# Seven block products for the last 768 tokens of the first MLP

**Profiler page.** One profiled execution on the slowest core, in us unless ns is written; L12 is line 12 of the kernel. 1 busy time (PEld: TensorE's weight loads), 2 busy tenths in 40 slices (PEclk: granted clock), 3 DMA queues, 4 the chain that ended last, 5 costly groups with the idle time before them and its releaser, 6 DMA issues.

```text
span 864.8 us, 15369 instructions
## 1 busy us (share of the span) xinstructions
PE 851.4 (98%) x5961; PEld 792.3 (92%) x5961; DVE 500.5 (58%) x822; ACT 405.7 (47%) x981; POOL 190.0 (22%) x231
## 2 busy tenths in 40 slices
PE   8999999999999999999999999999999999999998
PEld 6899999999989999999999889988989889898986
DVE  6754555545544542343336676678675778676663
ACT  6653454344433532232224565466564565555552
POOL 6789233443324426441000000000000000000000
PEclk9999999999999999999999999999999999999999
DMA  9972269536953544651267594434564434544301
GB/s 313 354 190 89 80 212 230 139 98 219 221 159 99 166 122 152 213 189 61 86 240 259 149 321 127 122 111 121 159 222 119 120 114 121 161 145 122 110 1 73
DMA packets 85304, 136.37 MB, mean 158 GB/s; under 512 B 6000, under 2 KB 38896, under 8 KB 85232
## 3 DMA queue, kind: packets, MB, share of 16 engines
q1 hardware_dynamic: 82496, 126.21, 45.8%
q0 software_dynamic: 2736, 9.18, 5.7%
HBM read 102.86 MB, written 32.51 MB: 157 GB/s over the span
## 4 chain that ended last, share of the span: by engine, by line
PE 91%; DMA 3%; DVE 2%; ACT 2%; POOL 1%; issue 1%; SPq 0%; DVEq 0%; ACTq 0%; POOLq 0%
PE ps L822 22%; PE ps L726 21%; PE ps L755 21%; PE ps L794 20%; DMA vd<-v_in 2%; PE ps L677 1%; PE ps L658 1%; PE ps L635 1%; PE ps L607 1%; ACT ps L904 1%; PE ps L650 1%; PE ps L662 1%; DMA vb<-vx_in 1%; DMA qkd<-qkf_in 0%; PE ps L629 0%
## 5 line engine op out<-in xcount | busy, mean ns | idle before, releaser
L794 PE MATMUL ps<-x7h,wr 128*128 128x384 f32 x672 | 145.5, 338 | 3.4 <-DVE hid L1263 1.6
L794 PEld LDWEIGHTS ps<-x7h,wr 128*128 128x128 f32 x672 | 121.0, 188 | 19.7 <-DVE hid L1263 2.7
L726 PE MATMUL ps<-xh,wi_hi 128*128 128x384 f32 x384 | 131.3, 342 | 0.6 <-issue 0.2
L755 PE MATMUL ps<-gh,wo_hi 128*128 128x384 f32 x384 | 130.6, 340 | 0.0
L755 PE MATMUL ps<-gl,wo_hi 128*128 128x384 f32 x384 | 128.6, 335 | 0.0
L726 PE MATMUL ps<-xh,wi_lo 128*128 128x384 f32 x384 | 128.5, 335 | 0.0
L726 PE MATMUL ps<-xl,wi_hi 128*128 128x384 f32 x384 | 128.5, 335 | 0.0
L755 PE MATMUL ps<-gh,wo_lo 128*128 128x384 f32 x384 | 128.4, 334 | 0.0
L1248 DVE TENSOR_TENSOR ps<-ps,fn 128x384 f32<-128x384 f32 x96 | 54.2, 565 | 126.5 <-ACT fn L937 126.3
L822 PE MATMUL ps<-w_hi,g2l 128*128 128x512 f32 x288 | 114.1, 396 | 0.0
L822 PE MATMUL ps<-w_lo,g2h 128*128 128x512 f32 x288 | 113.7, 395 | 0.0
(11 more groups left out here) (139 smaller groups left out, 1367.0 us busy)
## 6 DMA issues: line engine op xcount, KB each, us to landing
wr<-w_seven SPq DMA_DIRECT2D x168, 256.0 KB, 2.7
w_seven<-prep SPq DMA_DIRECT2D x32, 448.0 KB, 4.2
qk<-qkx_in SPq DMA_DIRECT2D x20, 512.0 KB, 5.5
w_split<-prep_out SPq DMA_DIRECT2D x16, 512.0 KB, 3.9
qkd<-qkf_in POOLq DMA_DIRECT2D x9, 640.0 KB, 8.0
vb<-vx_in SPq DMA_DIRECT2D x20, 256.0 KB, 4.7
y_between<-stage SPq DMA_DIRECT2D x6, 768.0 KB, 4.7
xr<-y_between SPq DMA_DIRECT2D x6, 768.0 KB, 6.2
```

The costliest lines, as they stand in the source:

```text
L726: mm = MM(ps[:, h_bank(s), 0:NT], w, xx[:, kc, :], start=(n == 0), stop=(n == last))
L755: mm = MM(ps[:, j, 0:NT], w[:, c % 4, cols], gg[:, :], start=(first and n == 0), stop=(last and n == 2))
L794: mm = MM(ps[:, bank, 0:NT], weights[:, hl, kc, :].bitcast(F32R), xx[:, kc, :], start=(i in (0, 1, 3) and n == 0), stop=(n == 3 * HALF - 1 ...
```

**Timings so far.**

| | before |
|---|---|
| device time, median of 3 | 868.48 us (867.03 to 868.67) |
| profiled execution, time | 866.56 us |
| profiled execution, span | 864.8 us |
| granted TensorE clock | full in all 40 slices |
| busy: PE, DVE, ACT, POOL | 851.4, 500.5, 405.7, 190.0 us |
| share of PE in the chain that ended last | 91% |
| first MLP's last contraction and first block product | about 475 us |
| last preparation of weights' sums on GpSimd (POOL) | starts at 327.1 us |

**Task.**

```python
def _attn_ref(q, k, v):                      # q, k, v: (4, 8, 576, 64) f32
    ...                                      # Sd = 144: q, k, v averaged over groups of 4 positions
    out_up = np.repeat(sm_attn(q_d, k_d, v_d), 4, axis=2)
    mask = np.abs(pos[:, None] - pos[None, :]) < 4
    ...
    return (out_up + np.matmul(softmax(where(mask, scores, -1e6)), v))

def _moe_ref(x, w_in, w_out):                # x (2304, 512), w_in (512, 2048), w_out (2048, 512)
    h = x @ w_in
    g = h - np.tanh(h)
    return (g @ w_out).astype(np.float32)

def _moe2_ref(x, w_in, w_out):               # same shapes
    h = x @ w_in
    g = h * np.cos(h)
    return (g @ w_out).astype(np.float32)

def reference(**kwargs):
    attn_out = _attn_ref(**attn_kwargs)
    x = attn_out.transpose(0, 2, 1, 3).reshape(B * S, H * D)
    x = _moe_ref(x=x, **moe_kwargs)
    return _moe2_ref(x=x, **moe2_kwargs)
```

**Change tried.** The first MLP's tiles 4 and 5 are replaced by one turn of eight windows, built as in the second MLP: for each pair of hidden chunks seven products of six matmuls, and `contract1`, where each of the old 384-token contractions for both tiles becomes a matmul of 512 and one of 256 columns with the same weights. The attention's output for these tokens is read where it lies in SBUF. The sums of the first MLP's weights are made per window by GpSimd from a fresh load (four sums, then the low parts), with the high parts by ScalarE, and written over parts of the weights that are used no more. The second MLP's output weights are no longer split through DRAM; they are loaded once, and ScalarE and VectorE split them in windows 0 to 6 of the second MLP. The result between the MLPs lies in DRAM by rows of all tokens, and the second MLP's buffers are rearranged.

```diff
+TILE_ENDS = (384, 768, 1152, 1536)
+TILES = len(TILE_ENDS)
+WIDTHS = tuple(e - a for a, e in zip((0,) + TILE_ENDS, TILE_ENDS))
+NT = max(WIDTHS)
 STEPS = TILES * FC
+HN = 384
+TURNS1 = (T - TILE_ENDS[-1]) // (2 * HN)
+ITEMS = TILES + TURNS1
+N2 = 384
...
+    if w == 0:
+        return (2, 4, 6, 8, 10, 11, 12)[i]
+    if w == 1:
+        return SIDE_FIRST + (0, 0, 0, 1, 2, 3, 4)[i]
+    if w < WINDOWS1:
+        return SIDE_FIRST + KC * (2 * w - 3) + (1, 2, 3, 4, 5, 6, 8)[i]
+    before, w = SIDE_FIRST + KC * (2 * WINDOWS1 - 3), w - WINDOWS1
     if w < 2:
-        return SIDE_FIRST // 2 * w + min(i + 1, SIDE_FIRST // 2)
+        return before + KC * LAST // 2 * w + min(i + 1, KC * LAST // 2)
     late = max(0, w - (WINDOWS - 7))
     inside = (2, 4, 5, 7, 9, 10, 12) if w < WINDOWS - 7 else (2, 4, 5, 7, 8, 9, 11)
-    return SIDE_FIRST + 2 * UNITS2 * (w - 2) - late + inside[i]
+    return before + KC * LAST + 2 * UNITS2 * (w - 2) - late + inside[i]
...
+        def part_of_x(t, half, i):
+            c = (TILE_ENDS[-1] + (2 * t + i) * HN) % RING
+            return x[:, HALF * half:HALF * (half + 1), c:c + HN]
+        def block1_of(t, i):
+            half, tile = ((0, 0), (1, 0), (0, 0), (0, 1), None, (1, 1), (1, 0))[i] or (None, None)
+            return t3_first[:, :, :] if i == 4 else part_of_x(t, half, tile)
...
+        def sums_at(v):
+            both = []
+            for w in (wi_hi, wi_lo):
+                rows = w[:, 2 * KC * (v % 2):2 * KC * (v % 2 + 1), :].rearrange("p (n z) c -> p n (z c)", n=2)[:, :, 0:2 * 512]
+                both.append(rows.rearrange("p n (m o c) -> p n m o c", o=2, c=P)[:, :, :, 0, :])
+            return both
+        def raw_sums(v):
+            return raw[v % 2][:, :, :].rearrange("p (n c) (f x) -> p n (c f) x", n=2, f=2)
+        def weights1(v, i, hl, kc):
+            w = (wi_hi, wi_lo)[hl]
+            if i in (2, 3, 4, 5):
+                q = (1, 2, 0, 3)[i - 2]
+                return w[:, (2 * (v % 2) + q // 2) * KC + kc, q % 2 * 2 * P:q % 2 * 2 * P + P]
+            c, half = {0: (2 * (v % NP) + 1, 0), 1: (2 * (v % NP) + 1, 1), 6: (2 * (v % NP), 1)}[i]
+            return w[:, c // 4 * KC + half * HALF + kc, c % 4 * P:(c % 4 + 1) * P]
+        def o1_count(e, j):
+            return KC * (STEPS + e) + j + 1
+        def w2_pieces(w):
+            return range(0, 4) if w == 0 else range(2 * w + 2, 2 * w + 4) if w < NP - 1 else ()
...
             def load_w2o(n):
-                sp.wait_ge(o_done, after(o_last(STEPS - FC + 4 * n + 3)))
-                for hl, dst in enumerate((w2_lo[n], w2_hi[n])):
-                    sp.dma_start(dst[:, :, :], w2o[4 * n:4 * n + 4, :, hl, :].rearrange("c p n -> p c n")).then_inc(w2o_ld[n], 16)
-            def load_out(c):
-                if c >= 4:
-                    sp.wait_ge(out_stored[c % 4], 16 * (c // 4))
-                sp.dma_start(prep_out[c % 4][:, 0, :], w2_out[c * P:(c + 1) * P, :]).then_inc(out_ld[c % 4], 16)
-            def store_out_split(c):
-                sp.wait_ge(out_split, after(2 * c + 2))
-                sp.dma_start(w2o[c], prep_out[c % 4][:, :, :]).then_inc(out_stored[c % 4], 16)
+                sp.wait_ge(o_done, after(o1_count(2 * NP * (TURNS1 - 1) + 4 * n + 3, KC - 1)))
+                sp.dma_start(w2_raw[n][:, :, :], w2_out[n * 512:(n + 1) * 512, :].rearrange("(c p) n -> p c n", p=P)).then_inc(w2o_ld[n], 16)
+            def load_raw(v):
+                if v >= 2:
+                    sp.wait_ge(s_split, after(v - 1))
+                p = v % NP
+                sp.dma_start(raw[v % 2][:, :, :], w_in[:, 2 * p * P:2 * (p + 1) * P].rearrange("(a p) n -> p a n", p=P)).then_inc(
+                    raw_ld[v % 2], 16)
             def store_y(t):
-                sp.wait_ge(ev_act, after(2 * t + 2))
-                sp.wait_ge(ev_dve, after(2 * t + 2))
-                sp.dma_start(y[t], stage[:, :, :].rearrange("p a n -> p (a n)")).then_inc(y_stored, 16)
+                sp.wait_ge(ev_act, after(copies_upto(t)))
+                sp.wait_ge(ev_dve, after(copies_upto(t)))
+                first = t * NT
+                if t < TILES - 1:
+                    sp.dma_start(y[:, :, first:first + NT], stage[:, :, :]).then_inc(y_stored, 16)
+                elif t < TILES:
+                    for i in range(2):
+                        sp.dma_start(y[:, 2 * i:2 * i + 2, first:first + NT], stage_last[i][:, :, :]).then_inc(y_stored, 16)
+                else:
+                    for i in range(2):
+                        sp.dma_start(y[:, 2 * i:2 * i + 2, first + WIDE_ROW:first + 2 * HN], y_rest[i][:, :, :]).then_inc(y_stored, 16)
+                        for j in range(2):
+                            sp.dma_start(y[:, 2 * i + j, first:first + WIDE_ROW], y_wide[i][:, j, :]).then_inc(y_stored, 16)
...
-            store_prep(PREPS - 1)
-            sp.wait_ge(gathered, after(NU))
-            for c in range(4):
-                load_out(c)
-            for c in range(FC):
-                if c in (6, 14):
-                    store_y(next_store)
-                    next_store += 1
-                store_out_split(c)
-                if c + 4 < FC:
-                    load_out(c + 4)
-            while next_store < 5:
+            while next_store < TILES - 1:
                 store_y(next_store)
                 next_store += 1
+            store_prep(PREPS - 1)
             sp.wait_ge(prep_stored, 32 * PREPS)
-            for i in range(4):
-                sp.wait_ge(out_stored[i], 16 * FC // 4)
+            load_raw(0)
+            sp.wait_ge(gathered, after(NU))
+            sp.wait_ge(x1l_done, after(5))
+            load_raw(1)
+            for v in range(2, 5):
+                load_raw(v)
+            store_y(TILES - 1)
+            load_raw(5)
             load_w2o(0)
-            sp.wait_ge(h_done, after(STEPS - FC + 8))
+            load_raw(6)
+            load_raw(7)
+            load_w2o(1)
             load_x2(0)
-            for k in range(4):
-                load_wr(k)
-            load_w2o(1)
-            sp.wait_ge(h_done, after(STEPS - FC + 12))
-            for k in range(4, RINGW):
+            for k in range(8):
                 load_wr(k)
             load_w2o(2)
+            for k in range(8, RINGW):
+                load_wr(k)
             for k in range(RINGW, WINDOWS * GROUPS7):
                 w, i = (k - RINGW) // GROUPS7, (k - RINGW) % GROUPS7
                 if w == 2 and i == 0:
-                    store_y(TILES - 1)
+                    store_y(ITEMS - 1)
                     load_w2o(WG - 1)
...
+            def contract1(e, j):
+                c = e + (1 if e % 2 == 0 else -1)
+                first, last = e == 0, e == 2 * NP - 1
+                if j == 0:
+                    pe.wait_ge(g1h_done, after(e + 1))
+                if first:
+                    pe.wait_ge(ev_act if j < 2 else ev_dve, after(2 * (TILES - 1) + j % 2 + 1))
+                hi, lo = wo_hi[c // 4], wo_lo[c // 4]
+                cols = slice(j * P, (j + 1) * P)
+                rest = 2 * HN - WIDE_ROW
+                for n, (w, gg) in enumerate(((hi, g1h[e % 2]), (lo, g1h[e % 2]), (hi, g1l[e % 2]))):
+                    if j == 0 and n == 2:
+                        pe.wait_ge(g1l_done, after(e + 1))
+                    MM(ps[:, j, :], w[:, c % 4, cols], gg[:, 0:WIDE_ROW], start=(first and n == 0), stop=(last and n == 2))
+                    mm = MM(ps[:, 4 + j // 2, j % 2 * rest:(j % 2 + 1) * rest], w[:, c % 4, cols], gg[:, WIDE_ROW:],
+                            start=(first and n == 0 and j % 2 == 0), stop=(last and n == 2 and j % 2 == 1), skip_group_check=True)
+                mm.then_inc(o_done, 1)
...
+                if w < WINDOWS1:
+                    blocks, ready_h, ready_l, n_of = (x1h[i], x1l[i]), x1h_done, x1l_done, w // NP
+                    weights_of = lambda hl, kc: weights1(w, i, hl, kc)
+                    if i in (2, 3, 4, 5):
+                        pe.wait_ge(s_split, after(w + 1))
+                else:
+                    blocks, ready_h, ready_l, n_of = (x7h[i], x7l[i]), x7h_done, x7l_done, (w - WINDOWS1) // NP
+                    slot = (k - GROUPS7 * WINDOWS1) % RINGW
+                    weights_of = lambda hl, kc: wr[slot][:, hl, kc, :].bitcast(F32R)
+                    pe.wait_ge(wr_ld[slot], 16 * ((k - GROUPS7 * WINDOWS1) // RINGW + 1))
...
                 if n < SIDE_FIRST:
                     contract(STEPS - LAST + n // KC, range(n % KC, n % KC + 1))
-                else:
-                    contract2((n - SIDE_FIRST) // UNITS2, (n - SIDE_FIRST) % UNITS2)
+                elif n < SIDE_FIRST + KC * 2 * WINDOWS1:
+                    contract1((n - SIDE_FIRST) // KC, (n - SIDE_FIRST) % KC)
+                else:
+                    n -= SIDE_FIRST + KC * 2 * WINDOWS1
+                    contract2(n // UNITS2, n % UNITS2)
...
+            def tanh1(e):
+                sc.wait_ge(added, after(3 * (e // 2) + (3 if e % 2 == 0 else 2)))
```

(236 more changed lines are left out.)

265 lines of the change are left out of this document (148 added, 117 removed).

**Outcome.** The kernel now needs 1.1% more time.

| | before | after |
|---|---|---|
| device time, median of 4 | 868.58 us (867.03 to 870.99) | 878.03 us (875.81 to 880.45) |
| ratio, 95% interval | | 1.0107 (1.007 to 1.0144) |
| profiled execution, time and span | 866.56, 864.8 us | 880.45, 878.7 us |
| span from the last hidden matmul of step 63 (the turn's start) to the end | 524.2 us | 533.5 us |
| mean granted clock | 1.000 | 0.992 |

The kernel became slower by 9.4 us. The two profiled executions differ by 13.9, but 4.6 of that lie ahead of the turn (it starts at 340.60 us in the one, at 345.15 in the other), and the medians less the spans from there on are alike, 344.4 and 344.5 us. So the traces are compared from the turn on, where they differ by 9.3 us, nearly as the medians do.

The account below looks back on a forecast made before the run. TensorE was taken to bound the kernel; -8.3 + 0.5 + 4.8 + 1.5 - 1.2 = -2.7 us gave 865.8 us, range 862.0 to 869.3, chances 0.62 faster, 0.24 the same, 0.14 slower.

Parts of the forecast that it names:

- 48 matmuls fewer: Hidden products of tiles 4 and 5: 384 matmuls of 384 columns become 336 in the new turn, 8.3 us off the path.
- 256-column matmuls: Contractions split into 512 and 256 columns: short matmuls with a new weight load each run slightly slower, 0.5 us added.
- wait at the first window: Turn's first window, product 2: GpSimd's low parts ready some 9 us in, TensorE asks at 4.2; wait of 4.8 us.
- waits at windows 1 and 2: Window 1 of the turn: no contractions before its fourth product and ScalarE late, 1.5 us more.
- second MLP's start: Its first windows lost about 2.2 us; twice the contractions beside them remove most, less added splits and copies: -1.2 us.
- The strongest way to the other side: Waits chained through window 2 by GpSimd's sums and ScalarE's high parts, 256-column matmuls at 0.13 us: 871 us; slower 0.14.

**Why the prediction was wrong.**

The kernel was forecast at 865.8 us, faster by 2.7, and it took 878.03, slower by 9.4. The direction was wrong and the range, 862.0 to 869.3 us, too low.

**Main cause.** TensorE waits 8.2 us at the turn's third product because GpSimd turns to the second window's weights before it has made the first window's low parts. With the two calls of GpSimd swapped and nothing else, the time fell from 878.03 to 871.33 us, 6.7 of the 9.4 us. In the traces the wait fell from 8.2 to 3.5 us; what was won beyond these 4.7 us lies in half clocks and later waits that didn't come, and whether they hang on the swap isn't shown. The rest are more hand-overs where one engine's queue holds a late instruction ahead of a needed one, and the half clock that follows idle time. With those orders changed too and the same work the kernel took 865.31 us, 2.2 less than the kernel before measured beside it (867.5).

Term by term, from the turn's start to the end:

| | forecast | measured |
|---|---|---|
| 48 matmuls fewer | -8.3 | -8.3 |
| 256-column matmuls | +0.5 | 0 |
| wait at the first window | +4.8 | +8.4 |
| half clock behind it | 0 | +2.0 |
| waits at windows 1 and 2 | +1.5 | +3.7 |
| second MLP's start | -1.2 | +3.6 |
| sum | -2.7 | +9.4 |

The span measured from the turn's start differs by 9.3. Idle times are given here with the 0.17 us by which TensorE's next matmul would have come sooner. Three terms failed: the first wait with its half clock (5.6 us too low), the waits of the next two windows (2.2) and the second MLP's start (4.8, and of the wrong sign).

- **The work that goes: right.** Eight windows of 42 products take the place of 384 hidden matmuls; in the turn's steady part 117 matmuls run in each 20 us, 0.171 us each.
- **256-column matmuls: nothing, not 0.5 us.** The 0.118 us of a short matmul was read from a row of seven whose first, behind a wait, is slower; singly the others start 0.11 us apart. In the turn 256 columns behind 512 cost 0.12 us, their share by columns.
- **The first wait: right mechanism, wrong size.** "Ready some 9 us into the turn": the low parts were ready 12.4 us into it, and TensorE asked at 4.2. Two terms were too small. VectorE's fifth split, put at about the turn's start by an estimate from the order of its queue, ended 2.6 us after it, and the second window's sums took 3.7 us and not 2.8; the load (3.8 us) and the low parts (2.3) were right. Part of both is that VectorE and GpSimd read SBUF together: in the turn's approach two splits took 2.90 us beside GpSimd's four sums, where two in a row take 1.8 elsewhere, and the four sums took 5.12 us, where 3.2 suffice later in the turn; one of the second window's sums took 1.32 us beside a split in place of 0.74. That explains, by estimate, 1.1 of the 2.6 us and 0.6 of the 0.9. The other 1.5 us are the split's place in VectorE's queue, and the other 0.3 the price of a sum, 0.74 us and 0.08 to the next and not 0.7. The slow first sums cost nothing by themselves, since GpSimd waited 5.7 us for the next load behind them. An instruction of VectorE with an operand in PSUM kept its 0.55 us beside them. The Trainium skill, in SBUF — State Buffer, section "SBUF: two separate sides", says that an operation of VectorE with two SBUF inputs and one of GpSimd that reads SBUF lock a shared port pair against each other for the whole instruction; the trace agrees, 2.90 us for 1.8 and 5.12 for 3.2. No run takes the two apart, so what the sharing cost the kernel is argued from the rows alone.
- **The clock: not thought of.** The kernel before had the full clock in every slice, and the prediction left it there though it forecast a wait of 4.8 us. Idle for 8.2 us, TensorE came back at 0.50, 1.2 GHz, for about 4.6 us, and 2.0 us were lost. With all but 1.8 us of the wait filled by matmuls that nobody reads, the products behind it ran at full speed.
- **Window 1's 1.5 us: nearly right,** it was 2.1 (a wait of 1.93 us). Window 2 was forecast without a wait and lost 1.6 us, ScalarE having waited 6.4 us for the last tile's store; this part didn't come in every run.
- **The second MLP's start: the step that failed most.** "With twice the contractions beside them most of that goes" held TensorE's side work to be what the waits lacked. But its first windows wait for ScalarE and VectorE. Before the change the splits of the seven blocks were done by 472.8 us, 2.7 us ahead of the table load that stands before ScalarE's first copy; now the last of them ran right up to it, and a late tanh chunk (0.82 us) had come between the load (1.28 us) and the copy. The wait there, 0.47 us before, became 1.89, the two of 0.58 us behind it stayed, one of 0.43 came to them, and in the profiled run a half clock cost 1.6. So the start lost 3.6 us where 1.2 were to be won. (The 2.2 us of loss before the change are those three idle times with their restarts; the 26 and 24 matmuls in place of 29 that were named for them come to 8 x 0.172 = 1.4.) With ScalarE's copy moved ahead alone, nothing was won (878.63 us), since VectorE's addition then stood behind a low part that had become late; with both moved the wait of 1.89 us was gone (874.03 us), and the two of 0.58 were left.
- **The strongest way to the other side,** 871 us by waits through window 2 and slow 256-column matmuls, had the chain of waits but neither clock nor second MLP. The matmuls were not slow.

The losses add to one another only in part. With the first wait taken away altogether (the first window computing with other weights) the kernel took 872.88 us and not the 867.6 of a plain difference: TensorE reached the second window sooner, and its wait there for ScalarE grew from 1.9 to 5.3 us. The Trainium skill, in PSUM — Partial Sum Buffer, section "Engine vs sequencer instructions", has it that the queues of ScalarE, VectorE and GpSimd are strictly first in, first out; every hand-over here agrees, the 5.3 us above all.

Open: why equal waits of 1.9 us were followed by the half clock in one run and by the full clock in another, why the third window's waits came only in some runs, and so how much of each run's gain beyond the removed wait belongs to its edit.

**What to carry to other kernels.**

When work is taken off the bottleneck engine and its feeders are given new work, walk every feeder's queue in order through the first windows and ask of each instruction what it waits for and who needs what stands behind it; put what the bottleneck needs next first, on all engines of a chain at once, since moving it on one alone moves the wait. Price an idle stretch of some microseconds on TensorE with the slower matmuls behind it. Price VectorE and GpSimd instructions from rows in which both run, if they will.

**What the runs showed of the hardware that was not expected.**

- In the wait of 8.2 us the granted clock fell inside the idle time: 1.00 up to 351.9 us, 2.4 us into the wait, and 0.50 from 352.0 on. It fell inside that of 5.3 us too (first window computing with other weights). Behind shorter waits it fell only after TensorE had started again. The waits of 3.5 us (GpSimd's order alone, rows below), 3.3 (all orders changed), 2.1 (ScalarE's copy first) and, where it fell at all, 1.9 us show it 0.3 to 1.2 us behind, with 0.50 for 3.4 us from there.

```profile
352.70:353.00 0.30, 0.30 (x2) 0.30 (x3) 0.30 (x1) 0.00 (x0) 0.30 (x1) 1.00 0.00 0
353.10:356.40 3.30, 3.30 (x12) 3.30 (x12) 0.28 (x1) 0.49 (x1) 3.06 (x4) 0.50 0.54 159
```

- Waits of 0.3 to 1.8 us left the clock at 1.00 in all traces from the turn on. Those of 1.9 us went either way: at the second MLP's start the half clock came in the kernel of the change (0.50 from 486 to 488 us) and not with GpSimd's order alone (1.00), in the second window only in the run with the first wait filled (0.50).
- At 1.2 GHz matmuls of 384 columns are 0.320 us apart, at 2.4 GHz 0.173: the half clock costs a factor of 1.85.
- 256 columns with a weight load of their own take 0.12 us behind a matmul of 512 at 0.23, together what two of 384 take, so the loads cost nothing there.
